# One fold for two heads: high and low output rows added by VectorE, 144 block-diagonal columns

**Profile.** How to read it: one execution, slowest core, us unless ns; L and a number is a source line. 1 busy time by engine, 2 the same in 40 slices (tenths; PEclk the granted TensorE clock), 3 DMA queues, 4 the chain that set the end, 5 groups by cost and what they waited for, 6 DMA issues and landing times.

```text
span 681.6 us, 12018 instructions
## 1 busy us (share of the span) xinstructions
PE 672.3 (99%) x3917; PEld 598.3 (88%) x3918; DVE 458.1 (67%) x967; ACT 348.2 (51%) x698; POOL 263.3 (39%) x359
## 2 busy tenths in 40 slices
PE   8999999999999999999999999999999999999998
PEld 5899999999899999989988988888888888888886
DVE  7988888889998889414411226666676666766664
ACT  7688888888787892224411234333443333433332
POOL 6799787877789971312015201400026000000000
PEclk9999999999999999999999999999999999999999
DMA  6777685765545601891013028100012000010001
GB/s 208 193 208 203 174 257 145 237 169 170 130 117 145 218 23 28 307 335 34 31 62 107 18 66 266 40 0 0 0 47 77 0 0 0 10 54 0 0 1 62
DMA packets 43986, 70.56 MB, mean 104 GB/s; under 512 B 4268, under 2 KB 21420, under 8 KB 43940
## 3 DMA queue, kind: packets, MB, share of 16 engines
q1 hardware_dynamic: 38932, 57.40, 28.2%
q0 software_dynamic: 2560, 8.39, 4.1%
q10 hardware_dynamic: 2448, 4.20, 1.6%
HBM read 34.60 MB, written 17.30 MB: 76 GB/s over the span
## 4 chain that ended last, share of the span: by engine, by line
PE 88%; DVE 3%; POOL 2%; SPq 2%; DMA 2%; ACT 2%; issue 1%; ACTq 0%; DVEq 0%; POOLq 0%
PE bank L1047 7%; PE bank L1345 6%; PE bank L1347 6%; PE bank L1346 6%; PE bank L1357 6%; PE bank L1359 6%; PE bank L1358 6%; PE bank L1066 4%; PE bank L1068 4%; PE bank L1030 4%; PE bank L1031 4%; PE bank L1286 3%; PE bank L1290 3%; PE bank L1288 3%; PE bank L1184 3%; PE bank L1183 3%
## 5 line engine op out<-in xcount | busy, mean ns | idle before, releaser
L1456 ACT ACTIVATE probs<-bank,raffine 128x768 f32<-128x768 f32 x96 | 95.3, 992 | 34.1 <-DVE raffine L1744 33.8
L1736 DVE TENSOR_REDUCE bank<-bank 128x1 f32<-128x768 f32 x96 | 92.4, 962 | 10.2 <-PE bank L1031 8.5
L1047 PE MATMUL bank<-cst,probs 128*128 128x128 f32 x576 | 80.9, 274 | 1.4 <-DVE pt_lo L1752 1.0
L1605 ACT ACTIVATE wi_hi<-ff_raw 128x512 fp32r (+1 forms) x48 | 30.3, 632 | 91.5 <-PE bank L1347 91.4
L1047 PEld LDWEIGHTS bank<-cst,probs 128*128 128x128 f32 x576 | 67.3, 140 | 9.5 <-issue 3.2
L1752 DVE TENSOR_TENSOR pt_lo<-bank,pt_hi 128x384 fp32r<-128x384 f32 x128 | 70.2, 549 | 7.4 <-ACT pt_hi L1473 6.2
L1345 PE MATMUL bank<-x_hi,wi_hi 128*128 128x512 f32 (+1 forms) x192 | 74.4, 387 | 0.0
L2036 DVE SCALAR_TENSOR_TENSOR ht_lo<-bank,ht_hi 128x512 fp32r<-128x512 f32 x28 | 19.0, 689 | 81.7 <-ACT ht_hi L1547 81.7
L1346 PE MATMUL bank<-x_lo,wi_hi 128*128 128x512 f32 (+1 forms) x192 | 73.9, 385 | 0.0
L1347 PE MATMUL bank<-x_hi,wi_lo 128*128 128x512 f32 (+1 forms) x192 | 73.8, 385 | 0.0
L1066 PE MATMUL bank<-pt_hi,v_split 128*128 128x384 f32 x192 | 72.8, 379 | 0.0
(11 more groups left out here) (339 smaller groups left out, 1652.1 us busy)
## 6 DMA issues: line engine op xcount, KB each, us to landing
stacks<-nat SPq DMA_DIRECT2D x84, 192.0 KB, 3.9
y_slots<-zeros SPq DMA_DIRECT2D x14, 512.0 KB, 3.8
w_raw<-in_moe_w SPq DMA_DIRECT2D x6, 1024.0 KB, 10.1
ff_raw<-in_moe_w_in SPq DMA_DIRECT2D x8, 512.0 KB, 7.2
ff_raw<-in_moe_w_out SPq DMA_DIRECT2D x4, 1024.0 KB, 10.1
y_slots<-y_sb ACTq DMA_DIRECT2D x14, 256.0 KB, 2.0
v_raw<-in_v SPq DMA_DIRECT2D x16, 192.0 KB, 4.4
x_rows<-x_out SPq DMA_DIRECT2D x8, 384.0 KB, 3.3
```

Of the source, the lines that this page charges most:

```text
L1047: mm = pe.transpose(lane[1 + hf][:, t * P:t * P + P], probs[:, m % 3, kt * P:kt * P + P], C["ident"])
L1456: act.activation(probs[:, m % 3, :].rearrange("p (a c) -> p a c", a=2), s_ps[m % 2], ACT.Exp, bias=raffine[:, col, 1:2], scale=raffine[:, ...
L1736: dve.tensor_reduce(rmin_ps[n % 2], s_ps[n % 2], AX.XY, ALU.min).then_inc(rmin_done, 1)
```

**Starting point.**

| what | value |
|---|---|
| time, median of 3 (lowest, highest) | 683.72 us (681.94, 685.96) |
| profiled execution: its time, its span | 683.42 us, 681.6 us |
| busy over the span: PE, PEld, DVE, ACT, POOL | 672.3, 598.3, 458.1, 348.2, 263.3 us |
| busy from 50 to 250 us, in attention: PE, PEld | 198.26, 191.55 us of 200 |
| the same: DVE, ACT, POOL | 178.64, 165.54, 165.86 us |
| granted TensorE clock, from 50 to 250 us | 1.00 |
| chain that ended last: share of PE | 88% |

**Task.**

```python
q_bits = (np.einsum('bhsd,dk->bhsk', q, proj) > 0)      # 6 bits, k alike
mask = q_bucket[:, :, :, None] == k_bucket[:, :, None, :]
scores = np.where(mask, scale * np.matmul(q, k.transpose(0, 1, 3, 2)), -1e9)
scores = scores - np.max(scores, axis=-1, keepdims=True)
attn = np.exp(scores)
attn = attn / (np.sum(attn, axis=-1, keepdims=True) + 1e-09)
x = np.matmul(attn, v)                                  # -> [B*S, H*D] = [1536, 512]
logits = x @ w_gate + modality_bias[modality_id]        # [1536, 8]
e_idx = np.argmax(logits, axis=1)
# out[mask] = gate_w * (relu(x @ w1[e]) @ w2[e]); then (g(x @ w_in)) @ w_out, F = 2048
```

**Modification.**

- `comb`, the constant that the fold multiplies by, is made for a pair of heads: 144 columns, block-diagonal. Rows 0 to 63 belong to the even head and rows 64 to 127 to the odd one. A fold takes half of the queries of both heads, so there are 16 folds of three matmuls with 144 columns in place of 32 with 72.
- The high and low rows are no longer added by the fold: ScalarE copies the low 64 rows of the bank to SBUF (`low_out`) and VectorE adds the high 64 rows, straight from PSUM, to them, into the head's half of `ot`. For odd heads GpSimd writes v's high part into rows 64 to 127. The bank is free for the next values after VectorE's addition.
- `ot` holds both halves; the folds are put at other places of the table of units, with a PSUM bank region of 432 columns.
- Row sums, reciprocals and normalisations are done once for two heads (16 times in place of 32), the additions to the logits stay 16.
- The minimum of a row is written to SBUF in place of PSUM, and scale and bias of the exponential come from one VectorE operation in place of two.
- Three small matmuls of the early routing are taken out of the loop over the units and stand ahead of it.

```diff
@@ -209,18 +210,23 @@
         v_split = a("v_split", [P, 2, QT, P], F32R)
-        comb = a("comb", [P, HEADS, COMB])
+        comb = a("comb", [P, KD, BOTH])
-        ot = a("ot", [P, HALF])
+        low_out = a("low_out", [P, HALF])
         raffine = a("raffine", [P, 12, 2])
-        rsum, rden, rinv = a("rsum", [P, 2, QT]), a("rden", [P, 2, HT]), a("rinv", [P, HT])
-        x_out = a("x_out", [P, 2, QT, 2 * COMB])
+        least = a("least", [P, 2, 2])
+        rsum, rden, rinv = a("rsum", [P, 2, QT]), a("rden", [P, 2, HT, 2]), a("rinv", [P, HT * 2])
+        x_out = a("x_out", [P, 2, QT, BOTH])
+        att.close()
+        att = ExitStack()
+        a("under_ot", [P, 16 * SEQ + 2 * QT * (HD + P) + 4 * P])
+        ot = a("ot", [P, 2, HALF])
         att.close()
         att = ExitStack()
         a("under_pairs", [P, 2 * KD * F + 2 * FC * D + KD * F + FC * D + 2 * FC * BLOCK + 2 * BT * D])
...
@@ -364,12 +370,12 @@ 
 
-        UNIT = [("fq", 0), ("k", 0), "fold", ("fq", 1), ("k", 1), "fold",
-                ("fk", 0), ("q", 0), "fold", ("fk", 1), ("q", 1), "fold"]
+        UNIT = [[("fq", 0)], [("k", 0)], [], [("fold", 0)], [("fq", 1), ("k", 1)], [],
+                [("fold", 1)], [("fk", 0), ("q", 0)], [], [("fk", 1)], [("q", 1)], []]
         AHEAD = {"q": 2, "k": 1, "fq": 1, "fk": 1}
         EARLY_UNITS = [[], [], [("fk", 0, 0), ("fk", 1, 0)], [("fq", 0, 0), ("fq", 1, 0)], [("fq", 0, 1)], [("fq", 1, 1)],
-                       [("fk", 0, 1)], [("fk", 1, 1)], [("fold", 0, None)], [("q", 0, 2)], [("q", 1, 2)],
-                       [("fold", 1, None)]]
+                       [("fk", 0, 1)], [("fk", 1, 1)], [], [("q", 0, 2)], [("q", 1, 2)], []]
+        LAST_FOLDS = {STEPS + 2: 2 * PAIRS - 2, STEPS + QT - 1: 2 * PAIRS - 1}
         first_bank = lambda kind, hf: bank[:, (4 if kind[-1] == "k" else 6) + hf, 0:HALF]
 
         def units_at(n):
...
@@ -656,9 +666,10 @@
                 if h >= 2:
                     pool.wait_ge(av_done, QT * (h - 1))
                 pool.wait_ge(v_in[h % 2], 16 * (h // 2 + 1))
-                pool.tensor_copy(v_split[:, h % 2, :, 0:HD], v_raw[:, h % 2]).then_inc(v_hi_done, 1)
+                hi, lo = (TOP, BOT) if h % 2 == 0 else (BOT, TOP)
+                pool.tensor_copy(v_split[:, h % 2, :, hi], v_raw[:, h % 2]).then_inc(v_hi_done, 1)
                 pool.wait_ge(v_hi_done, h + 1)
-                pool.tensor_tensor(v_split[:, h % 2, :, HD:P], v_raw[:, h % 2], v_split[:, h % 2, :, 0:HD],
+                pool.tensor_tensor(v_split[:, h % 2, :, lo], v_raw[:, h % 2], v_split[:, h % 2, :, hi],
                                    ALU.subtract).then_inc(v_split_done, 1)
 
             def k_lows(hf, pair):
...
@@ -940,15 +951,16 @@
                 pe.wait_ge(split, split_no(hf, pair))
                 pe.matmul(p_ps, w_bits[:, side], lo[:, cols], start=False, stop=True).then_inc(feat_made, 1)
 
-            def fold(half, p_ps):
-
-
-                pe.wait_ge(ot_ready, half + 1)
-                if half == 0:
+            def fold(no, p_ps):
+
+
+                pair, hf = divmod(no, 2)
+                pe.wait_ge(ot_ready, 4 * pair + 3 + hf)
+                if no == 0:
                     pe.wait_ge(gate_in, 64)
                 for t in range(HT):
-                    mm = pe.matmul(p_ps[:, t * COMB:t * COMB + COMB], ot[:, t * P:t * P + P],
-                                   comb[:, half // 2 % HEADS, :], start=True, stop=True)
+                    mm = pe.matmul(p_ps[:, t * BOTH:t * BOTH + BOTH], ot[:, hf, t * P:t * P + P],
+                                   comb[:, pair % KD, :], start=True, stop=True)
                 mm.then_inc(comb_made, 1)
 
             def wait_unit(unit):
...
@@ -1475,18 +1487,20 @@
 
             def row_sums(half):
 
+                pair, hf = half // 4, half % 2
                 act.wait_ge(exp_done, 3 * half + 3)
-                if half >= 2:
-                    act.wait_ge(norm_step, half - 1)
-                act.activation(rden[:, half % 2], rsum[:, (half // 2) % 2, half % 2 * HT:half % 2 * HT + HT], ACT.Copy,
+                if pair:
+                    act.wait_ge(norm_step, 2 * pair + hf - 1)
+                act.activation(rden[:, hf].rearrange("p t d -> p d t"), rsum[:, :, hf * HT:hf * HT + HT], ACT.Copy,
                                bias=1e-9).then_inc(rden_made, 1)
 
             def outputs(half):
 
+                to, of = (TOP, BOT) if half // 2 % 2 == 0 else (BOT, TOP)
                 act.wait_ge(av_done, 3 * half + 3)
                 if half:
-                    act.wait_ge(comb_made, half)
-                act.activation(ot[:], o_ps, ACT.Copy).then_inc(ot_ready, 1)
+                    act.wait_ge(ot_ready, half)
+                act.activation(low_out[to], o_ps[of], ACT.Copy).then_inc(low_ready, 1)
 
             def first_w2(fc):
 
...
@@ -1733,16 +1748,14 @@ 
                 dve.wait_ge(score_made, n + 1)
-                dve.tensor_reduce(rmin_ps[n % 2], s_ps[n % 2], AX.XY, ALU.min).then_inc(rmin_done, 1)
+                dve.tensor_reduce(least[:, n % 2, 1:2], s_ps[n % 2], AX.XY, ALU.min).then_inc(rmin_done, 1)
 
             def row_scale(n):
 
                 col = n % 12
                 dve.wait_ge(rmin_done, n + 1)
-                least = rmin_ps[n % 2]
-                dve.tensor_scalar(raffine[:, col, 0:1], least, MISS / 2, -1.0, ALU.is_lt, ALU.mult)
-                dve.tensor_scalar(raffine[:, col, 1:2], least, MISS / 2, least, ALU.is_lt, ALU.mult
-                                  ).then_inc(rbias_done, 1)
+                dve.scalar_tensor_tensor(raffine[:, col, :], least[:, n % 2, 1:2].broadcast_to([P, 2]), MISS / 2,
+                                         least[:, n % 2, :], ALU.is_lt, ALU.mult).then_inc(rbias_done, 1)
 
             def turned(m, hf):
 
...
@@ -1752,23 +1765,32 @@
                 dve.tensor_tensor(pt_lo[part], lane[1 + hf].rearrange("p (k c) -> p k c", k=HT), pt_hi[part],
                                   ALU.subtract).then_inc(pt_ready, 1)
 
-            def inverses(half):
-                dve.wait_ge(rden_made, half + 1)
-                if half:
-                    dve.wait_ge(norm_done, half)
-                dve.reciprocal(rinv[:], rden[:, half % 2]).then_inc(norm_step, 1)
-
-            def normalise(half, p_ps):
+            def outputs(half):
 
                 pair, par, hf = half // 4, half // 2 % 2, half % 2
-                dve.wait_ge(norm_step, half + 1)
-                dve.wait_ge(comb_made, half + 1)
-                if half % 4 == 0 and pair >= 2:
+                rows = (TOP, BOT)[par]
+                dve.wait_ge(low_ready, half + 1)
+                if pair:
+                    dve.wait_ge(comb_made, 2 * pair - 1 + hf)
+                dve.tensor_tensor(ot[rows, hf], o_ps[rows], low_out[rows], ALU.add).then_inc(ot_ready, 1)
+
+            def inverses(no):
+                dve.wait_ge(rden_made, no + 1)
+                if no:
+                    dve.wait_ge(norm_done, no)
+                dve.reciprocal(rinv[:], rden[:, no % 2].rearrange("p t d -> p (t d)")).then_inc(norm_step, 1)
+
+            def normalise(no):
+
+                pair, hf = divmod(no, 2)
+                dve.wait_ge(norm_step, no + 1)
+                dve.wait_ge(comb_made, no + 1)
+                if hf == 0 and pair >= 2:
                     dve.wait_ge(x_stored, 16 * (pair - 1))
                     dve.wait_ge(logits_step, 2 * (pair - 1))
-                dve.tensor_tensor(x_out[:, pair % 2, hf * HT:hf * HT + HT, par * COMB:par * COMB + COMB],
-                                  p_ps[:, 0:HT * COMB].rearrange("p (t c) -> p t c", t=HT),
-                                  rinv[:].unsqueeze(2).broadcast_to([P, HT, COMB]), ALU.mult
+                dve.tensor_tensor(x_out[:, pair % 2, hf * HT:hf * HT + HT, :].rearrange("p t (d c) -> p (t d) c", d=2),
+                                  bank[:, 5, 0:HT * BOTH].rearrange("p (a c) -> p a c", c=COMB),
+                                  rinv[:].unsqueeze(2).broadcast_to([P, 2 * HT, COMB]), ALU.mult
                                   ).then_inc(norm_done, 1)
 
             sq = lambda name: C[name].rearrange("p (a b) -> p a b", a=E)
...
@@ -1873,30 +1894,31 @@
 
             def step(n):
                 units = units_at(n)
-                half = units[0][1] if units and units[0][0] == "fold" else None
+                folded = next((unit[1] for unit in units if unit[0] == "fold"), None)
+                if n % 3 == 2 and n >= 8:
+                    outputs((n - 8) // 3)
                 if 2 <= n < STEPS:
                     maxima(n)
                 if 0 <= n - 2 < STEPS:
                     turned(n - 2, 0)
                 if 2 <= n < STEPS:
                     row_scale(n)
-                if half is not None:
-                    inverses(half)
+                if folded is not None:
+                    inverses(folded)
                     for fc in LOW_PIECES.get(n, ()):
                         first_w2(fc)
```

(106 more changed lines are left out.)

**Predicted.** The prediction took TensorE to set the pace where the change acts: 683.7 us, less 11 us for fewer folds, plus 3.3 us for bank waits, later maxima and a longer end, gives 676 us, range 669.5 to 684 us.

**Outcome.** Slower: a run takes 3.5% more time than it did.

The changed kernel takes 706.89 us (median of 6, 705.37 to 708.01) against 683.97 us for the kernel before, measured beside it. The two medians divide to 1.034; the ratio of the fast runs on record, which is used from here on, is 1.035 (95% interval 1.034 to 1.037), 3.5% slower. The profiled execution has a span of 704.9 us.

What follows compares the result with a forecast made beforehand.

Steps and rivals of the forecast that it cites:

- TensorE bounds attention, and waits little: Between 50 and 250 us, TensorE sets the pace: busy 198.3 of 200 us, waiting 1.4 us for others.
- half of the folds save 11 us of TensorE: Folds on TensorE: 32 taking 25.7 us become 16 of about 0.93 us, saving 11 us, all on the path.
- one small operation for scale and bias in place of two saves VectorE perhaps 10 us: Per query tile, VectorE loses one of two partly overlapped operations (0.147 or 0.212 us), perhaps 10 us in all.
- the addition's wait for the bank is worth 3 us, with later minima, and the longer end 0.3 us: Output bank free after 1.1 us at best; some of 32 passes wait 0.1 to 0.4 us: 3 us with later maxima, end 0.3.
- VectorE's load, 93% of the stage: VectorE's load grows only 2 us while the period shrinks some 4%, so it is busy 93% of the stage, not 89%.
- the 17.6 us for the additions: On the way out of PSUM, VectorE adds once per half head: 32 of about 0.55 us, 17.6 us.
- the 5 us for fewer reciprocals and normalisations: VectorE loses half the reciprocals and the fixed cost of half the normalisations, 5 us together.
- The strongest way to the other side: VectorE sets the pace; half heads wait 0.5 us for additions, exponentials come later: 16 against 11 us, 688 us; slower by over 0.5%: 0.11.

**Why the prediction was wrong.**

The main cause of the 3.5% is that two small pieces of VectorE's work were put where other engines wait for them, and they take longer there than their size says. The first is the one operation for scale and bias, which waits for GpSimd. With the row's minimum read from PSUM in place of SBUF (and the bias left at 0) the operation took 0.15 us in place of 0.43 us, and the ratio to the kernel before fell from 1.035 to 1.009. The second is the addition of high and low rows, which holds the output bank. With it alone taken out the ratio fell to 1.011. With both changes it was 0.998. The two make each other worse: on top of the folds each costs 1.1% to 1.3% by itself (1.009 and 1.011 against 0.998), and together they cost 3.7%.

- **That TensorE bounds attention, and waits little: right for the kernel before.** It had 1.4 us of waits in 200. With 17.6 us more work for VectorE, whose result no engine waits for, the kernel before still needed 29.5 us for a pair of heads.
- **That half of the folds save 11 us of TensorE: right in size, wrong in what reaches the end.** The weight loads of the folds fell from 25.7 to 13.6 us. But with both costs taken out the kernel was only 0.2% faster than before. A pair of heads took 28.5 us in place of 29.5, though the folds freed 1.5 us of it (four of 0.80 against two of 0.85); the missing 0.5 us isn't explained. And a lead of 7.8 us over the kernel before, five sixths through attention, shrank to 3.0 us at its end. By the trace 3.9 us went into one wait for a copy that stood behind a weight load in its DMA queue, and more into a stretch at half clock after it.
- **That one small operation for scale and bias in place of two saves VectorE perhaps 10 us: wrong, and this is the step that failed first.** The 96 operations cost 41.7 us against about 27 us for the pairs (0.28 us for the overlapping two). Both inputs lie in SBUF, and when one of GpSimd's two-input operations or casts is running, the operation ends with it: 0.15 us when GpSimd is idle, 0.45 us in the median, up to 1.21. With one input moved to PSUM all took 0.14 to 0.16 us, 14.3 us together, and the saving was there: 12 us. The operation stands between the minimum and the exponential, so ScalarE's waits for it rose from 26.2 to 49.6 us in 200 us of attention. In the kernel before it alone cost 1.2%. The Trainium skill has the rule, in "SBUF — State Buffer", section "Who interferes with whom": a VectorE instruction with two SBUF inputs contends with a GpSimd instruction that reads SBUF, and one with at most one SBUF input, outside the two-port modes, doesn't. The trace agrees for both (399 ns against 149 ns on the mean of 50 to 250 us). The trace of the kernel before had the sign too, a VectorE operation on 48 elements, both inputs in SBUF, of 0.88 us beside one of GpSimd, where later ones of this size took 0.21 us:

```profile
155.02 1.00 POOL L688 TENSOR_TENSOR nat<-q_even,nat 128x384 fp32r<-128x384 f32 x1
...
155.21 0.88 DVE L1804 SCALAR_TENSOR_TENSOR key<-dlt,cst 128x48 f32<-128x48 f32 x1
...
260.09 0.21 DVE L1957 SCALAR_TENSOR_TENSOR key<-dlt,cst 128x48 f32<-128x48 f32 x1
```

- **That the addition's wait for the bank is worth 3 us, with later minima, and the longer end 0.3 us: right in kind, about a sixth of the size.** Without the addition the kernel was some 17 us faster. The forecast took a free VectorE: copy 0.49 us, then 0.55 us. In the trace of one half head the copy was done at 148.31 us and VectorE came to the addition at 149.59, behind the split of a tile and a feature mask, which stood behind the small operation that waited for GpSimd. The bank was held for 2.3 us there and for 1.8 us on the mean of 32, where ScalarE's copy alone had held it for 0.49 us; TensorE had come back to it after 1.32 us in the kernel before. At the end TensorE waited 1.7 us for the addition before the last fold, where 0.3 us were forecast.
- **That VectorE's load, 93% of the stage, is the risk: the wrong measure.** It was 91% in the changed kernel (50 to 250 us). Of the terms in it, the 17.6 us for the additions and the 5 us for fewer reciprocals and normalisations came as forecast (from 17.5 to 12.6 us for these; the rows that it names for them don't hold them). From 50 to 200 us the kernel before with the single operation has VectorE busy 93% and loses 1.2%; with the extra additions it is busy 95% and loses 0.3%. ScalarE's wait for the scale follows the time better: 26.2 us in the kernel before, 31.7 with the extra additions, 36.2 with the single operation.
- **The strongest way to the other side, 688 us by a VectorE that sets the pace and an addition that every half head waits for,** named the right mechanism for one of the two causes and lacked the other.

The forecast of 676 us was 31 us too low. About 25 us (3.7%) are the two pieces, for which it had allowed 3.3 us; the rest is that the folds brought 1 us to the end in place of 11.

How much of the addition's cost is the held bank and how much the minima that it puts back wasn't separated. Nor was it tested whether VectorE's load counts in the changed kernel.

**What to carry to other kernels.**

Before two small operations are merged into one, look where the new one's inputs lie: with both in SBUF it can wait for GpSimd. The trace shows this not as a wait but as duration: small VectorE operations of one shape take 0.15 us at one time and as long as GpSimd's instruction at another. Cost a new step between two engines by the time until the engine comes to it in its order, not by its duration, and judge an engine by what waits for it rather than by its busy share. And when a stage gets faster, look at what stands ahead in the DMA queue of the copies that it will now want earlier.

**What the runs showed of the hardware.**

- A VectorE operation with both inputs in SBUF that started under a GpSimd cast or two-input operation ended 0.01 to 0.02 us after GpSimd's end, 68 of 75 times in the changed kernel. Six of the other seven began so late in it that their 0.15 us reached past its end anyway, and one ended 0.46 us after it, for a reason that the trace doesn't show. Under GpSimd's one-input scaling of 384 elements (1.17 us) the operation did not wait: 0.15 us each of 8 times, and two of these began in the middle of it. The Trainium skill, "SBUF — State Buffer", section "SBUF: two separate sides", has the ports that the two engines share held for the whole instruction; this case's trace doesn't show that for the scaling.
- TensorE ran no matmul from 210.5 to 214.37 us in the changed kernel with one input from PSUM and without the addition. Its granted clock was at half (1.2 GHz) from 214 us to shortly before 220 us, though matmuls ran again from 214.37 us; the 128x384 matmul took 0.52 us there against 0.34 us.
- 17.6 us of VectorE work, whose result no engine waits for, in a stage where VectorE was already busy 90% cost 0.3%.
